# Attention and two perceptron layers on one core: a new order of TensorE's work in every slot, one bank moved to ScalarE, filler transposes, and an earlier copy of outputs

## The diff under test

In `double_slot` and `mix_slot` the same score matmuls, input transposes and rest transposes are issued in another order; single transposes of `turn_input` and `turn_rest` can now stand between matmuls, for which both take a range. In slots 1 to 3 of a pair the first bank of head 0 (`e[3] == 0`) is emptied by ScalarE and no longer by VectorE, as the second still is; the banks of head 1 stay with ScalarE. In the first pair's slots there are new transposes whose result is overwritten (`fill`, `fill_rest`), and a `keep_busy` grows from 12 to 34. In the perceptron ScalarE copies outputs before it splits the weights that are due, not after. In the two slot bodies only the new lines are shown below; the old ones are in the listing above.

```diff
@@ -217,11 +217,12 @@
                 if e[0] in ("big", "rest"):
                     i = (e[1] + LAG) % SLOTS
                     if e[0] == "rest":
                         return i != 0
-                    return e[3] == 1 if i == MIX else e[2] == 1 or i == 0
+                    return e[3] == 1 if i == MIX else e[2] == 1 or e[3] == 0 or i == 0
                 return e[0] == "q" or e[0] == "k" and e[2] > 0
@@ -748,36 +749,58 @@
                             for half in range(2):
                                 turn(score_ps[:, half * 4 * BANK:half * 4 * BANK + HALF], ident, half)
-                    def turn_rest(n, half):
-                        e = ("rest", n)
-                        if half == 0:
+                    def fill(p, i, count):
+                        at = AT[entries(p, i)[0]]
+                        into = [ORDER[at + half][2] for half in range(2)]
+                        for e in into:
+                            wait_bank_free(pe, e)
+                        for _ in range(count):
+                            for half in range(2):
+                                turn(bank(into[half])[:, 0:HALF], ident, half)
+                    def fill_rest(n, count):
+                        wait_bank_free(pe, ("rest", n))
+                        for _ in range(count):
+                            turn(bank(("rest", n))[:, 0:HALF], ident, 0)
+                    def turn_rest(n, half, hds=range(2)):
+                        e, count = ("rest", n), heads_of(n)
+                        if half == 0 and hds[0] == 0:
                             pe.wait_ge(probs_made, PASSED[n])
                             wait_bank_free(pe, e)
-                        else:
+                        elif hds[0] == 0:
                             pe.wait_ge(rest_half_made, n + 1)
-                        for hd in range(heads_of(n)):
-                            c = half * heads_of(n) + hd
-                            last = turn(bank(e)[:, c * HALF:(c + 1) * HALF], probs[:, n % SETS, hd, BIG * P:S], half)
-                        last.then_inc(bank_filled if half else rest_half_made, 1)
-                    def turn_input(e, half):
+                        for hd in hds:
+                            if hd < count:
+                                c = half * count + hd
+                                last = turn(bank(e)[:, c * HALF:(c + 1) * HALF], probs[:, n % SETS, hd, BIG * P:S], half)
+                                if hd == count - 1:
+                                    last.then_inc(bank_filled if half else rest_half_made, 1)
+                    def turn_input(e, half, tiles=range(3)):
                         what, p, first, count = e
-                        if half == 0:
+                        if half == 0 and tiles[0] == 0:
                             if what == "k":
                                 pe.wait_ge(k_loaded, 32 * (p + 1))
                             else:
                                 pe.wait_ge(q_sum_made, p + 1)
                             wait_bank_free(pe, e)
-                        else:
+                        elif tiles[0] == 0:
                             pe.wait_ge(input_half_made, prep_number(e) + 1)
-                        for c in range(count):
-                            of = (k_raw if what == "k" else q_sum)[:, first + c, :, :].rearrange("p h d -> p (h d)")
-                            last = turn(bank(e)[:, c * P + half * HALF:c * P + (half + 1) * HALF], of, half)
-                        last.then_inc(bank_filled if half else input_half_made, 1)
+                        for c in tiles:
+                            if c < count:
+                                of = (k_raw if what == "k" else q_sum)[:, first + c, :, :].rearrange("p h d -> p (h d)")
+                                last = turn(bank(e)[:, c * P + half * HALF:c * P + (half + 1) * HALF], of, half)
+                                if c == count - 1:
+                                    last.then_inc(bank_filled if half else input_half_made, 1)
                     def weighted(e):
@@ -805,74 +828,88 @@
                         n = p * SLOTS + i - LAG
                         prep = [e for e in entries(p, i) if e[0] in ("k", "q")]
                         turned, scored = 0 <= n < TILES, exists(p)
+                        def rest(half, hds=range(2)):
+                            if turned:
+                                turn_rest(n, half, hds)
+                        def inputs(half, tiles=range(3)):
+                            for e in prep:
+                                turn_input(e, half, tiles)
+                        if p == 0 and i:
+                            fill(p, i, 16 if turned else 40)
                         if turned:
                             pe.wait_ge(probs_made, PASSED[n] - heads_of(n) + 1)
                             turn_big(n, 0)
...
+                            if p == 0:
+                                fill_rest(n, 12)
+                        if not scored:
+                            rest(0)
+                            inputs(0)
+                            rest(1)
+                            inputs(1)
+                        elif i == 0:
                             scores_begin(p, i)
...
+                            for w in range(3):
+                                score(p, i, 0, 0, w)
+                                score(p, i, 1, 2, w)
+                            rest(0)
+                            if p:
+                                pe.wait_ge(scores_drained, PASSED[p * SLOTS - 1])
+                            score(p, i, 1, 1, 0)
+                            score(p, i, 0, 2, 0)
+                            score(p, i, 1, 1, 1)
+                            score(p, i, 0, 2, 1)
+                            score(p, i, 0, 2, 2).then_inc(shared_bank_left, 1)
+                            score(p, i, 1, 1, 2)
+                            score(p, i, 0, 1, 0)
+                            rest(1, range(0, 1))
+                            inputs(0, range(0, 1))
+                            rest(1, range(1, 2))
+                            inputs(0, range(1, 2))
+                            pe.wait_ge(shared_bank_left, p * FULL + 1)
+                            score(p, i, 1, 0, 0)
+                            inputs(0, range(2, 3))
+                            score(p, i, 0, 1, 1)
+                            score(p, i, 1, 0, 1)
+                            score(p, i, 1, 0, 2).then_inc(scores_made[1], 1)
+                            score(p, i, 0, 1, 2).then_inc(scores_made[0], 1)
+                            inputs(1)
+                        else:
+                            scores_begin(p, i)
+                            score(p, i, 0, 2, 0)
+                            score(p, i, 1, 1, 0)
+                            score(p, i, 0, 2, 1)
+                            score(p, i, 1, 1, 1)
+                            score(p, i, 0, 2, 2).then_inc(shared_bank_left, 1)
+                            score(p, i, 0, 1, 0)
+                            score(p, i, 1, 1, 2)
+                            rest(0)
+                            score(p, i, 1, 2, 0)
+                            score(p, i, 0, 1, 1)
+                            score(p, i, 1, 2, 1)
+                            score(p, i, 0, 1, 2)
+                            score(p, i, 1, 2, 2)
+                            inputs(0, range(0, 1))
+                            pe.wait_ge(shared_bank_left, p * FULL + i + 1)
+                            score(p, i, 1, 0, 0)
+                            inputs(0, range(1, 3))
+                            rest(1)
+                            score(p, i, 0, 0, 0)
+                            score(p, i, 1, 0, 1)
+                            score(p, i, 0, 0, 1)
+                            score(p, i, 1, 0, 2).then_inc(scores_made[1], 1)
+                            inputs(1, range(0, 1))
+                            score(p, i, 0, 0, 2).then_inc(scores_made[0], 1)
+                            inputs(1, range(1, 3))
                         if turned and heads_of(n) == 2:
                             turn_big(n, 1)
                         if (p, i) == (PAIRS, 1):
@@ -888,51 +925,52 @@
                         n = p * SLOTS + MIX - LAG
                         prep = [e for e in entries(p, MIX) if e[0] in ("k", "q")]
                         turned, scored = 0 <= n < TILES, exists(p)
+                        if p == 0:
+                            fill(p, MIX, 16)
                         if turned:
                             pe.wait_ge(probs_made, PASSED[n] - 1)
                             turn_big(n, 0)
+                            if p == 0:
+                                fill_rest(n, 8)
                         if scored:
                             scores_begin(p, MIX)
+                            score(p, MIX, 0, 2, 0)
                             score(p, MIX, 1, 1, 0)
+                            score(p, MIX, 0, 2, 1)
```

(44 more changed lines are left out.)

## What the kernel has to compute

```python
def attention(q, k, v):                 # (4, 8, 1152, 64) each
    scale = 1.0 / np.sqrt(64)
    q_pool = q.reshape(4, 8, 576, 2, 64).mean(axis=3)
    scores = scale * np.matmul(q_pool, k.transpose(0, 1, 3, 2))
    scores = scores - np.max(scores, axis=-1, keepdims=True)
    attn = np.exp(scores)
    attn = attn / (np.sum(attn, axis=-1, keepdims=True) + 1e-09)
    return np.matmul(attn, v)           # (4, 8, 576, 64)

x = attention(q, k, v).transpose(0, 2, 1, 3).reshape(2304, 512)
h = x @ moe_w_in                        # 512 x 2048
x = (h * np.cos(h)) @ moe_w_out         # 2048 x 512
h = x @ moe2_w_in
g = np.where(h > 0, h, np.exp(np.minimum(h, 0)) - 1)
out = g @ moe2_w_out
```

## The kernel as it stood

| | |
|---|---|
| median of 3 runs | 1264.09 us (1258.89 to 1266.14) |
| profiled execution, its own time | 1264.52 us |
| its span in the trace | 1262.7 us |
| busy: PE, DVE, ACT, POOL | 98%, 65%, 51%, 40% |
| chain that ended last, on PE | 96% |
| attention | up to about 450 us |
| copies of a turned bank of 512 columns | ACT 526 ns, DVE 657 ns |
| all waits of PE that the view of waits lists | 17.0 us |

### Its profile

One profiled execution on the slowest core, in us unless ns is written; L12 is line 12 of the kernel. 1 busy time (PEld: TensorE's weight loads), 2 busy tenths in 40 slices (PEclk: granted clock), 3 DMA queues, 4 the chain that ended last, 5 costly groups with the idle time before them and its releaser, 6 DMA issues.

```text
span 1262.7 us, 26466 instructions
## 1 busy us (share of the span) xinstructions
PE 1241.6 (98%) x10104; PEld 1109.0 (88%) x10104; DVE 814.9 (65%) x1649; ACT 641.3 (51%) x1197; POOL 511.4 (40%) x584
## 2 busy tenths in 40 slices
PE   6999999999999999999999999998999999999998
PEld 6778777787777789999999999998999999999997
DVE  4787888888888779767676767773343434343433
ACT  3777777777777756434343434455432323232322
POOL 4677787787877657211111111126611111111110
PEclk8899999999999999999999999998999999999999
DMA  4233223322231123100000000013300000000000
GB/s 101 77 72 108 58 58 88 108 68 59 58 92 35 44 68 95 32 1 0 0 0 0 0 0 1 1 39 104 101 26 1 25 0 25 0 25 0 6 20 26
DMA packets 85631, 51.12 MB, mean 40 GB/s; under 512 B 40224, under 2 KB 75040, under 8 KB 85536
## 3 DMA queue, kind: packets, MB, share of 16 engines
q1 hardware_dynamic: 85536, 49.82, 14.4%
HBM read 45.09 MB, written 4.72 MB: 39 GB/s over the span
## 4 chain that ended last, share of the span: by engine, by line
PE 96%; DVE 1%; ACT 1%; issue 1%; DMA 1%; POOL 0%; SPq 0%; ACTq 0%; DVEq 0%; POOLq 0%
PE h_ps L660 31%; PE y_ps L690 31%; PE score_ps L711 12%; PE ring_ps L798 12%; PE ring_ps L729 9%; DVE probs L1235 0%; DMA k_raw<-in_k_dram 0%; DMA stage<-in_moe_w_in_dram 0%; ACT probs_t L986 0%; ACT probs L1004 0%; DVE act_out L1144 0%; DVE x_lo L1119 0%; PE score_ps L729 0%; DVE k_full L1262 0%; POOL w_out_early_lo L615 0%
## 5 line engine op out<-in xcount | busy, mean ns | idle before, releaser
L1060 ACT ACTIVATE g_hi<-act_out 128x384 fp32r<-128x384 f32 x192 | 100.8, 525 | 251.0 <-DVE act_out L1159 211.5
L551 POOL TENSOR_SCALAR probs<-probs,exp_inv 128x1152 f32<-128x1152 f32 x144 | 175.6, 1232 | 96.6 <-DVE exp_inv L1225 96.6
L1131 DVE TENSOR_SCALAR arg<-h_ps 128x384 f32<-128x384 f32 x96 | 53.5, 558 | 233.5 <-PE h_ps L660 233.5
L1004 ACT ACTIVATE probs<-probs,neg_max 128x1152 f32<-128x1152 f32 x144 | 181.2, 1259 | 30.6 <-DVE probs L1235 30.1
L660 PE MATMUL h_ps<-x_hi,w_in_late_hi 128*128 128x384 f32 x576 | 193.3, 336 | 0.0
L660 PE MATMUL h_ps<-x_hi,w_in_late_lo 128*128 128x384 f32 x576 | 193.3, 336 | 0.0
L660 PE MATMUL h_ps<-x_lo,w_in_late_hi 128*128 128x384 f32 x576 | 193.0, 335 | 0.0
L1235 DVE TENSOR_SCALAR_CACHE_REDUCE probs<-score_ps 128x1152 f32<-128x1152 f32 x128 | 168.7, 1355 | 31.7 <-PE score_ps L711 31.7
L630 POOL TENSOR_SCALAR arg<-arg 128x384 f32<-128x384 f32 x96 | 62.1, 647 | 304.7 <-DVE arg L1126 304.7
L630 POOL TENSOR_SCALAR act_out<-act_out 128x384 f32<-128x384 f32 x96 | 51.2, 533 | 316.4 <-ACT act_out L1052 316.4
L729 PEld LDWEIGHTS ring_ps<-ident,probs 64*128 64x128 f32 x2592 | 123.7, 139 | 35.4 <-issue 15.2
(11 more groups left out here) (103 smaller groups left out, 2913.9 us busy)
## 6 DMA issues: line engine op xcount, KB each, us to landing
k_raw<-in_k_dram SPq DMA_DIRECT2D x32, 288.0 KB, 4.3
v_raw<-in_v_dram SPq DMA_DIRECT2D x32, 288.0 KB, 3.1
q_raw<-in_q_dram SPq DMA_DIRECT2D x32, 256.0 KB, 3.8
stage<-in_moe_w_in_dram SPq DMA_DIRECT2D x32, 256.0 KB, 3.1
stage<-in_moe_w_out_dram SPq DMA_DIRECT2D x32, 256.0 KB, 2.7
out_dram<-stage SPq DMA_DIRECT2D x18, 256.0 KB, 2.1
q_raw<-in_q_dram SPq DMA_DIRECT2D x32, 32.0 KB, 3.6
```

The lines of the kernel that those rows point to most:

```text
L551: nc.gpsimd.tensor_scalar(probs[:, r, hd, :], probs[:, r, hd, :], exp_inv[:, r, hd:hd + 1], 1.0, ALU.mult, ALU.mult).then_inc(probs_made, 1)
L1004: nc.scalar.activation(probs[:, r, hd, :], probs[:, r, hd, :], ACT.Exp, bias=neg_max[:, r, hd:hd + 1], scale=-1.0, accum_out=exp_sum[:, r, ...
L1060: nc.scalar.activation(g_hi[:, j % HR, :], act_out[:, j % HR, :], ACT.Copy)\
```

## Forecast, written ahead of the run

TensorE was taken to bound attention and perceptron alike, through the overlap of its row halves and its waits. 1264 - 1 (new order less bank wait) - 1 (filler) - 4 (output copies) = 1258 us, range 1245 to 1269 us.

## Timing with the edit

Run time went up by 1.1%.

| | before | after |
|---|---|---|
| median of 4 runs | 1263.5 us (1258.9 to 1266.1) | 1278.7 us (1278.3 to 1279.0) |
| span of the profiled execution | 1262.7 us | 1277.2 us |
| busy PE, DVE, ACT, POOL | 98, 65, 51, 40% | 98, 62, 52, 40% |

The change made the kernel slower: the ratio after to before is 1.0114, interval 1.0099 to 1.0129, about 15 us.

What follows compares the result with a forecast made beforehand.

Steps and rivals of the forecast that it cites:

- gain of 13 us from the new order: First four slots of each pair, not MIX: 0.21 us saved per slot, 0.8 us a pair, 13 us in 16 pairs.
- loss of 12 us from the moved bank: Slots 1 to 3: input transposes wait for ScalarE to free the first bank, about 0.75 us a pair, 12 us in all.
- 1 us from the filler: At the start, granted clock 0.76 from 20 to 40 us: filler keeps it up, partly outlasts the waits, 1 us less.
- 4 us from the earlier copy of outputs: Layer two: TensorE's 3.7 us wait for output copies and the 5 us slow stretch shrink, up to 5 us, say 4.
- strongest way to the other side: ScalarE's late copy closes a loop: 0.5 us wait in three slots a pair, giving 1270 us; chance of slower 0.16.
- The size of the wait: Input transposes in slots 1 to 3: bank wanted about 1.25 us after scores begin, freed about 1.6; wait 0.2 to 0.4 us.
- The rule of the walk: Slot 2's score phase, each instruction starting only after the one ahead: old order 2.35 us, new order 2.13.

## Review

### Why the prediction was wrong

The prediction was 1258 us with a range from 1245 to 1269; the kernel took 1278.7 us. It added up a gain of 13 us from the new order, a loss of 12 us from the moved bank, 1 us from the filler and 4 us from the earlier copy of outputs. It named the cause of the loss, and as its strongest way to the other side a wait of 1.5 us a pair (1270 us). That wait came; the gain set against it did not.

**The main cause is the bank handed to ScalarE.** In slots 1 to 3 of each pair the first bank of head 0, whose place in the ring the input transposes take next, is emptied by ScalarE and no longer by VectorE. With that one line put back the changed kernel took 1256.6 us, 22.1 us less; with that line alone changed, the kernel before took 1293.6 us, 28.8 us more. ScalarE reaches the copy only behind its exponentials, in program order. In slot 2 it begins 0.95 us after the scores start, takes 0.57 us, and the input transposes follow at 1.66 us; with the bank on VectorE they start at 1.30 us. The Trainium skill, "TensorE: Matmul & The Clock Gate", section "Architectural detail: the array is 16× 32×32, not 1× 128×128", says that ScalarE takes its work strictly first in, first out; the trace agrees: the bank was filled by 219.3 us, when VectorE began to copy the one beside it, and ScalarE began its copy only at 219.99, with the exponential done.

**It is the place in the ring, not the load.** With the second bank moved to ScalarE instead, ScalarE had the same extra copies (19.2 us more busy between 48 and 430 us) and the kernel took 1256.7 us, as with none moved. That bank is wanted again 2.27 us after the scores begin, not 1.3.

**The size of the wait was the first step that failed.** The prediction said 0.2 to 0.4 us in each of three slots, 0.75 us a pair. Between the changed kernel and the one with the bank put back, the intervals differ by 0.72, 0.39 and 0.44 us, 1.56 us a pair. Slots 2 and 3 came out at the upper end or just above it; slot 1 was taken to be like them and is not. There the exponentials end 1.33 us after the first score, not about 1.05, since the scores of slot 1 start at once when VectorE has drained those of slot 0 (213.04 and 213.11), while in slot 2 they start 0.36 us after the drain (218.68 and 219.04). So the inputs of slot 1 start 1.95 us after the first score, against 1.26 with the bank put back. The kernel before has the same 1.33 us in its slot 1 (207.54 to 208.87), so this could have been read ahead of the run. The view of waits lists only half of the loss: 13.9 us, of which 2.2 us are there with the bank put back too. It counts the time in which all of TensorE stood, and for the first tenths one row half was still finishing its last score.

**The gain of the new order was the second step that failed.** The prediction walked both orders by hand, from the first score of a slot to the turning of head 1, letting an instruction start only after the one ahead of it. It found 2.35 us for the old order and 2.13 for the new, 0.21 us in each of four slots, 13 us. With the bank put back, the new order has pairs of 26.33 us against 26.18 before, a little slower, and 1256.6 us comes from what the start and the perceptron won. In slot 2 the trace has 2.30 us for the old order and 2.27 for the new.

What the walk left out are the copies that TensorE waits for. In slot 1, where no head 1 is turned, the gain is there: the products with v start 2.12 us after the first score, 0.21 us sooner. In slots 2 and 3 the turning of head 1 stands close behind ScalarE's copy of the rest: it starts 0.15 us after that copy ends, and in the old order 0.14 us, which is the distance at which the input transposes followed the copy that they waited for. With the rest turned sooner in slots 1 to 3 the turning of head 1 began 2.16 us after the first score, but the products with v then waited for the copy of the inputs, and the kernel took 1258.3 us. With rest and inputs both sooner it began after 2.11 us, the products again started only 0.15 us behind the copy of the inputs, and the kernel took 1257.6 us. So part of the gain is real there and is lost in the next wait; how much an order free of both would win was not measured.

In slot 0 the order itself loses. It turns the second half of the inputs behind all scores, so VectorE's copy of them ends late, and the products with v, which take its place in the ring, start 0.14 us behind it: 0.84 us after the turning of head 1 began, where it was 0.65. This is the 0.2 us by which the interval with MIX and slot 0 grew, from 9.61 to 9.82, in every kernel with the new order. VectorE's drain is late with it, and slot 1's first score comes 0.1 us later after the products of slot 0 (2.78 us against 2.68), which takes half of slot 1's gain. This is read from the traces; no run put the order of slot 0 back alone.

The rule of the walk is at fault too, though by the totals it had the old order only 0.05 us too long: in the kernel before, a score on row half 1 started at 213.52 us, ahead of transposes on row half 0 that stand before it in the program and started at 213.63. The Trainium skill, same page, section "Step-by-step: what each phase is for", says that "The MATMULs themselves stay in program order"; by these start times they did not when they used different row halves, and the measurement decides.

**The filler at the start was right in kind and too small in size.** It was to win 1 us net. The first products with v start at 43.0 us instead of 47.6, 4.6 us earlier. The granted clock between 20 and 40 us went from 0.76 to 1.00 of the upper level, so the scores there ran at the 2.4 GHz level instead of partly at 1.2. No run left the filler out alone: the new order of scores stands in the same stretch, and with the bank moved alone, in the old order and without filler, the first products already came at 46.1 us. That the filler won most of it is inferred. The filler's cost lay largely under the waits for the drains, of which the longest two were 3.0 and 2.4 us before and 0.7 and 0.2 us after. The Trainium skill, same page, section "HAM oscillation — how this bites in real kernels", tells of a kernel in which TensorE falls back to the lower clock in every wait between its groups of matmuls; the trace before agrees in these two, as the granted clock was 0.50 from 19.2 to 22.5 us and from 26.0 to 29.3, right behind the waits of 3.0 and 2.4 us.

**The earlier copy of outputs was right.** It was to win 4 us. The wait of 3.7 us is gone, the 5 us behind it run at a granted clock of 1.00 instead of 0.60, and the part from the last run of products with v to the end is 3.7 us shorter. It took 811.7 and 811.9 us in the two kernels with the outputs last, and 807.4 to 807.9 us in the five with the outputs first.

So the sum is, from the two traces: -4.6 at the start, +22.8 in the pairs, -3.7 behind them, +14.5 us of span. Of the 22.8 us, the trace with the bank put back has 1.2 us, which is the order; the other 21.6 us are the bank.

### What to carry to other kernels

In a ring of buffers that several engines empty, give each buffer to the engine that is free when the next user of that very buffer wants it; an engine with idle time on average can still be 0.4 to 0.8 us late each time, and moving the extra copy to the other buffer of the same pair cost nothing here. When an estimate carries a number from one slot to its neighbours, read the same interval in each of them first. A gain in overlap that is worked out on one engine has to carry the copies by other engines that this engine waits for; where the trace shows a copy ending just ahead of a matmul, work taken out of the matmul's way can be lost again in the wait for that copy, as it was here.

### What the runs showed of the hardware

By the start times in the trace, matmuls on different row halves did not start in program order: one of 512 columns started 0.11 us ahead of transposes that stand before it. From the end of a copy on ScalarE to the start of the matmul that waited for its bank, 0.14 us passed in slots 1 and 2 (214.92 to 215.06 and 220.56 to 220.70); behind VectorE's copy in slot 0 it was also 0.14 us (238.18 to 238.32).
